# x2 as one product of 512 columns a tile, with the routing logits summed on the chip's other engines

### What is the reference?

```python
# attention: B, H, S, D = 4, 8, 768, 64; 4 sinks, window 128
scores = scale * np.matmul(q, k.transpose(0, 1, 3, 2))
scores = np.where(is_sink | in_window, scores, -1e9)
a = softmax(scores)
x = np.matmul(a, v)                      # -> (3072, 512)
# bilinear block: w1, w2 (512, 1024), w3 (1024, 1024), w_out (1024, 512)
x2 = ((x @ w1) * (x @ w2)) @ w3 @ w_out
# experts: w_gate (512, 8), w1[e] (512, 1024), w2[e] (1024, 512)
logits = x2 @ w_gate + modality_bias[modality_id]
e_idx = np.argmax(logits, axis=1)
gate_w = softmax(logits)[token, e_idx]
out = gate_w * (np.maximum(x2 @ w1[e_idx], 0) @ w2[e_idx])
```

### What does the change do?

- x2 of a tile is one product of 512 columns in one bank, 24 matmuls instead of 48. w_fold has no gate columns, and gate_T, gate_parts and gate_sum are gone.
- w_gate is transposed in DRAM, and each of its 8 columns is loaded as a row broadcast to all partitions. For the first 7 groups the logit of a token and an expert is the sum over 512 products of the x2 row and that row. For 6 of the 8 experts GpSimd multiplies and ScalarE sums (18 pairs of 128x512 a group, two product buffers); for the other two VectorE does both in one instruction (6 a group).
- The last group gets its logits on TensorE: 4 transposes and 4 small products a tile.
- route_choice and route_rank come in the middle of the next round instead of at the end of the same one, and the scatter follows them.
- GpSimd makes the low part of u for 4 of the 8 chunks. x_out has one buffer instead of two, x_in for the bilinear block one, v_nat two instead of three. The probabilities are normalised in place, and the score products read 200 columns instead of 204.

```diff
-            x_out = sb("x_out", [P, 2, DM], F32, early)
+            x_out = sb("x_out", [P, DM], F32, early)
...
+        products = [product_a[:, :], padding[:, 0:DM]]
+        gate_homes = [gate_rows[:, 0, :], gate_rows[:, 1, :], gate_rows[:, 2, :], gate_rows[:, 3, :], x_in[:, 1, 0:DM]]
+        slot_of = (0, 1, 2, 3, 4, 0, 1, 4)
+        by_product = [(e, j) for j in range(GT) for e in range(4)] + [(e, j) for e in (5, 6) for j in range(GT)]
...
+        POOL_LO = (2, 3, 5, 6)
...
-                sp.wait_ge(x_stored[t.par], 16 * t.half + 16)
-                if t.no >= 2:
-                    sp.wait_ge(xT_lo_done, t.no - 1)
-                sp.dma_start(x_in[:, t.par, 0:DM], x_mid[bass.ds(general * N + t.no * P, P), :])\
-                    .then_inc(x_loaded[t.par], 16)
+                sp.wait_ge(x_stored, 16 * t.no + 16)
+                if t.no >= 1:
+                    sp.wait_ge(xT_lo_done, t.no)
+                sp.dma_start(x_in[:, 0, 0:DM], x_mid[bass.ds(general * N + t.no * P, P), :])\
...
+            def load_gate(g, e):
+                if g == 0 and e < 4:
+                    sp.wait_ge(gate_in[GATE_TURNED], 16)
+                elif e in (5, 6):
+                    sp.wait_ge(product_done, product_no(g, e - 5, GT - 1) + 1)
+                elif e in (0, 1):
+                    sp.wait_ge(product_done, product_no(g - 1, e + 5, GT - 1) + 1)
+                elif e == 7:
+                    sp.wait_ge(logit_ve, vector_no(g, 4, GT - 1) + 1)
+                elif g > 0:
+                    sp.wait_ge(logit_ve, vector_no(g - 1, 7, GT - 1) + 1)
+                sp.dma_start(gate_homes[slot_of[e]], gate_T[e, :].partition_broadcast(P)).then_inc(gate_in[slot_of[e]], 16)
...
+            sp.dma_start(gate_T[:, :], w_gate.rearrange("d e -> e d"), allow_slow_non_contiguous=True).then_inc(gate_in[GATE_TURNED], 16)
...
+            def product(g, e, j):
+                n = product_no(g, e, j)
+                pool.wait_ge(x2_taken, GT * g + j + 1)
+                pool.wait_ge(gate_in[slot_of[e]], 16 * gate_loads(g, e))
+                if n >= 2:
+                    pool.wait_ge(logit_act, n - 1)
+                elif n == 1:
+                    pool.wait_ge(pad_first, 3 * 16)
+                pool.tensor_tensor(products[n % 2], rows_out[j][:, 0:DM], gate_homes[slot_of[e]], ALU.mult).then_inc(product_done, 1)
+            def mlp_uT(g, k):
+                pool.wait_ge(uT_hi_done, 8 * g + k + 1)
+                pool.tensor_tensor(uT_w[:, 1, k, :], ab[:, k % 2, :], uT_w[:, 0, k, :].bitcast(F32), ALU.subtract).then_inc(uT_lo_pool, 1)
...
+                next_tile(ta)
+                if g > 0:
+                    for e in range(4):
+                        product(g - 1, e, 2)
+                normalise(ta, 0)
+                normalise(ta, 1)
+                if g > 0:
+                    for j in range(GT):
+                        product(g - 1, 5, j)
+                next_tile(tb)
+                mlp_uT(g, 2)
+                if g > 0:
+                    for j in range(GT):
+                        product(g - 1, 6, j)
+                mlp_uT(g, 3)
+                normalise(tb, 0)
+                normalise(tb, 1)
+                mlp_uT(g, 5)
+                next_tile(tc)
+                mlp_uT(g, 6)
+                if g > 0:
+                    for j in range(GT):
                         send_row(group_tile(g - 1, j))
+                normalise(tc, 0)
+                normalise(tc, 1)
+                for j in range(2):
+                    for e in range(4):
+                        product(g, e, j)
+            g = GROUPS - 1
+            for e in range(4):
...
                     for c in range(2 * quarter, 2 * quarter + 2):
-                        mm = triple(pe, o[:, 0:n], uT_w[:, 0, c, j * P:(j + 1) * P], uT_w[:, 1, c, j * P:(j + 1) * P],
-                                    wf_hi[:, c, cols], wf_lo[:, c, cols], c == 0, c == KF - 1)
+                        mm = triple(pe, o[:, :], uT_w[:, 0, c, j * P:(j + 1) * P], uT_w[:, 1, c, j * P:(j + 1) * P],
+                                    wf_hi[:, c, :], wf_lo[:, c, :], c == 0, c == KF - 1)
...
-            def gate_T(j):
-                pe.wait_ge(wf_whole, j + 1)
-                pe.wait_ge(wg_taken, j)
+            def last_turned(j):
+                pe.wait_ge(x2_taken, GT * (GROUPS - 1) + j + 1)
+                pe.wait_ge(x_ready, x_done(TILES))
+                pe.wait_ge(x2T_taken, j)
                 for c in range(KD):
-                    mm = pe.transpose(misc[:, c * P:(c + 1) * P], wf_one[:, c * P:(c + 1) * P], ident[:, :])
-                mm.then_inc(wfT_full, 1)
-            def gate_parts(j):
+                    mm = pe.transpose(attn[:, c * P:(c + 1) * P], rows_out[j][:, c * P:(c + 1) * P], ident[:, :])
+                mm.then_inc(x2T_full, 1)
+            def last_gates(j):
                 pe.wait_ge(const_in, 16 * 3)
-                pe.wait_ge(wfT_taken, j + 1)
+                pe.wait_ge(rank_read, GROUPS - 1)
+                pe.wait_ge(x2T_taken, j + 1)
                 for c in range(KD):
-                    mm = pe.matmul(misc[32 * c:32 * c + E, 0:P], gate_sb[:, c, :], wfT_one[:, c, :], start=True, stop=True,
-                                   skip_group_check=True)
-                mm.then_inc(gparts_full, 1)
-            def gate_sum(j):
-                pe.wait_ge(tables_ready, 2)
-                pe.wait_ge(gparts_taken, j + 1)
-                pe.matmul(misc[:, 0:E], lg[:, 0:P], selector[:, :], start=True, stop=True).then_inc(wg_full, 1)
...
-                for quarter in range(4):
-                    mlp_x2(g, 0, 0, quarter)
-                    mlp_x2(g, 0, 1, quarter)
+                mlp_x2(g, 0, 0, 1, 2, 3)
+                if g == GROUPS - 2:
+                    count(first_full, GROUPS - 2)
                 attn_probsT(tc)
-                mlp_x2(g, 1, 0, 0, 1, 2, 3)
+                mlp_x2(g, 1, 0, 1)
                 attn_values(tc)
-                mlp_x2(g, 1, 1, 0, 1, 2, 3)
-                mlp_x2(g, 2, 0, 0, 1, 2, 3)
-                mlp_x2(g, 2, 1, 0, 1, 2, 3)
...
+            mlp_x2(g, 1, 0, 1)
+            last_turned(0)
+            mlp_x2(g, 1, 2, 3)
+            last_gates(0)
             unit_x(0)
             unit_x(1)
-            mlp_x2(g, 2, 0, 0, 1, 2, 3)
-            mlp_x2(g, 2, 1, 0, 1, 2, 3)
+            mlp_x2(g, 2, 0, 1)
+            last_turned(1)
+            mlp_x2(g, 2, 2, 3)
+            last_gates(1)
...
-                act.wait_ge(x2_full, 2 * t.no + half + 1)
-                copy(rows_out[j][:, cols], x2_bank(j, half)[:, 0:cols.stop - cols.start]).then_inc(x2_taken, 1)
...
+            def logit(g, e, j):
+                n = product_no(g, e, j)
+                act.wait_ge(product_done, n + 1)
+                act.wait_ge(logits_added, g)
+                p = products[n % 2]
+                act.activation(p, p, ACT.Copy, accum_out=logit_raw[:, j, e:e + 1]).then_inc(logit_act, 1)
...
+            def logit(g, e, j):
+                ve.wait_ge(x2_taken, GT * g + j + 1)
+                ve.wait_ge(gate_in[slot_of[e]], 16 * gate_loads(g, e))
+                ve.wait_ge(logit_ve, vector_no(g, e, j))
+                ve.wait_ge(logits_added, g)
+                ve.tensor_tensor_reduce(unread[:, :], rows_out[j][:, 0:DM], gate_homes[slot_of[e]], 1.0, 0.0, ALU.mult, ALU.add,
+                                        logit_raw[:, j, e:e + 1]).then_inc(logit_ve, 1)
...
+                if g > 0:
+                    route_choice(g - 1)
```

More of the change, by code:

```diff
@@ L68, in build @@
     routed = nc.dram_tensor("routed", (E * REGION + P, ROW), F32, kind="Internal").ap()
+    gate_T = nc.dram_tensor("gate_T", (E, DM), F32, kind="Internal").ap()
     ctx = ExitStack()
@@ L104, in build @@
             before_T = sb("before_T", [P, P], F32, early)
-            scores = sb("scores", [P, H, 2, BLK], F32, early)
-            probs = sb("probs", [P, H, P], F32, early)
+            scores = sb("scores", [P, H, SEEN], F32, early)
+            gate_rows = sb("gate_rows", [P, 4, DM], F32, early)
             sink_probs = sb("sink_probs", [P, 3, SINKS, H], F32, early)
@@ L411, in build @@
         g_pTs = before_probsT[:, :, :].rearrange(flat)[:, 0:S]
-        g_out_x = x_out[0:D, 1, 0:P]
+        g_out_x = x_out[0:D, 0:P]
         def general_rounds(eng, work, per_block=None):
@@ L677, in _, with load_next @@
             sp.dma_start(routed[PAD_ROW:PAD_ROW + P, :], padding[:, :]).then_inc(pad_first, 16)
-            for t in tiles[GT:]:
-                store_x(t)
-                load_x(t)
+            def load_next(t):
                 if t.no + 2 < TILES:
                     load_qk(tiles[t.no + 2])
-                    load_v(tiles[t.no + 2])
-                    if t.no + 2 > QB and (t.no + 2) % QB == 1:
-                        load_v_sinks(t.b + 1)
+                if t.no + 1 < TILES:
+                    load_v(tiles[t.no + 1])
+                if QB < t.no + 2 < TILES and (t.no + 2) % QB == 1:
```

(152 more changed lines are left out.)

441 lines of the change are left out of this document (203 added, 238 removed).

### Where does the old version spend its time?

One profiled execution on the slowest core, in us unless ns is written; L12 is line 12 of the kernel. 1 busy time (PEld: TensorE's weight loads), 2 busy tenths in 40 slices (PEclk: granted clock), 3 DMA queues, 4 the chain that ended last, 5 costly groups with the idle time before them and its releaser, 6 DMA issues.

```text
span 879.8 us, 22177 instructions
## 1 busy us (share of the span) xinstructions
PE 864.5 (98%) x7992; PEld 810.2 (92%) x7992; DVE 623.3 (71%) x1482; ACT 381.6 (43%) x925; POOL 178.3 (20%) x289
## 2 busy tenths in 40 slices
PE   7999999999999999999999999999999999999996
PEld 5788999999999999999999999999999999999994
DVE  6766876875876875875876873348877777777774
ACT  4556534333333343343442442243455555555555
POOL 2352212222212222212222221101100000000001
PEclk9999999999999999999999999999999999999999
DMA  8735623123123123033123021152561113511111
GB/s 232 211 121 161 225 61 97 48 84 103 32 85 109 47 86 108 26 91 104 56 82 92 30 81 61 37 193 61 160 225 48 48 48 108 178 48 48 48 49 37
DMA packets 94296, 82.86 MB, mean 94 GB/s; under 512 B 51070, under 2 KB 74112, under 8 KB 94208
## 3 DMA queue, kind: packets, MB, share of 16 engines
q1 hardware_dynamic: 89728, 68.02, 26.4%
q0 software_dynamic: 4192, 13.66, 4.2%
q10 hardware_dynamic: 288, 0.00, 0.0%
HBM read 56.18 MB, written 25.54 MB: 93 GB/s over the span
## 4 chain that ended last, share of the span: by engine, by line
PE 97%; DMA 1%; ACT 1%; DVE 0%; issue 0%; POOLq 0%; SPq 0%; ACTq 0%
PE acc_a L344 7%; PE acc_b L344 7%; PE acc_a L346 6%; PE acc_b L346 6%; PE acc_a L345 6%; PE acc_b L345 6%; PE misc L340 4%; PE misc L338 4%; PE misc L339 4%; PE s_even L1006 3%; PE acc_a L338 3%; PE acc_b L338 3%; PE acc_b L340 3%; PE acc_b L339 3%; PE attn L339 2%; PE attn L340 2%
## 5 line engine op out<-in xcount | busy, mean ns | idle before, releaser
L866 POOL TENSOR_TENSOR probs<-scores,row_inv 128x256 f32<-128x256 f32 x96 | 67.2, 720 | 278.3 <-DVE row_inv L1975 278.3
L1448 ACT ACTIVATE ew<-raw_e 128x1024 fp32r (+1 forms) x92 | 93.1, 1050 | 12.0 <-issue 10.9
L344 PE MATMUL acc_a<-xT_w,w 128*128 128x384 f32 x256 | 89.4, 349 | 0.0
L344 PE MATMUL acc_b<-xT_w,w 128*128 128x384 f32 x256 | 87.9, 343 | 0.0
L346 PE MATMUL acc_a<-xT_w,w 128*128 128x384 f32 x256 | 86.6, 338 | 0.0
L346 PE MATMUL acc_b<-xT_w,w 128*128 128x384 f32 x256 | 86.5, 338 | 0.0
L345 PE MATMUL acc_a<-xT_w,w 128*128 128x384 f32 x256 | 86.5, 338 | 0.0
L345 PE MATMUL acc_b<-xT_w,w 128*128 128x384 f32 x256 | 86.5, 338 | 0.0
L1474 ACT ACTIVATE scores<-scores,neg_max 128x136 f32<-128x136 f32 x192 | 75.9, 397 | 20.6 <-DVE neg_max L1965 20.6
L1448 ACT ACTIVATE uT_w<-ab 128x384 fp32r<-128x384 f32 x64 | 33.3, 520 | 92.5 <-DVE ab L2027 92.5
L942 POOL DMA_INDIRECT out<-row_out,ids_i x24 | 25.6, 1065 | 222.5 <-DVE row_out L2144 212.1
(11 more groups left out here) (393 smaller groups left out, 2911.2 us busy)
## 6 DMA issues: line engine op xcount, KB each, us to landing
raw_e<-in_moe_w SPq DMA_DIRECT2D x24, 512.0 KB, 7.9
raw<-in_moe_w SPq DMA_DIRECT2D x16, 512.0 KB, 6.2
x_in<-routed SPq DMA_DIRECT2D x100, 64.0 KB, 2.1
v_nat<-in_v SPq DMA_DIRECT2D x24, 256.0 KB, 3.0
x_mid<-x_out SPq DMA_DIRECT2D x24, 256.0 KB, 2.0
x_in<-x_mid SPq DMA_DIRECT2D x24, 256.0 KB, 2.8
q_nat<-in_q SPq DMA_DIRECT2D x80, 64.0 KB, 2.3
k_nat<-in_k SPq DMA_DIRECT2D x80, 64.0 KB, 2.0
```

The source lines that it names most:

```text
L344: pe.matmul(o, w_hi, x_hi, start=start, stop=False, skip_group_check=True)
L866: pool.tensor_tensor(probs[:, at, side * HALF:(side + 1) * HALF], scores[:, at, side, SINKS:], row_inv[:, at].unsqueeze(2).broadcast_to([P ...
L1448: return act.activation(o, i, ACT.Copy)
```

### How long did it take before?

| what | value |
|---|---|
| time, median of 3 runs | 882.41 us |
| span of the profiled execution | 879.8 us |
| TensorE matmul busy | 864.5 us, 98% |
| TensorE weight load busy | 810.2 us, 92% |
| VectorE busy | 623.3 us, 71% |
| ScalarE busy | 381.6 us, 43% |
| GpSimd busy | 178.3 us, 20% |
| chain that ended last | TensorE 97%, DMA 1%, ScalarE 1% |
| granted TensorE clock | 9 tenths or more in each of 40 slices |

### Did it help?

Change in run time: +10.1%.

The kernel after takes 970.02 us (median of 4 runs, 969.64 to 974.49), the kernel before 882.32 us (median of 4, 881.71 to 883.55). The ratio is 1.1007, with a 95% interval from 1.0991 to 1.1023: 88 us slower, where 10 us faster was forecast.

The account below looks back on a forecast made before the run. TensorE was taken to bound the kernel, busy for 98% of the span at full clock. Savings net of the last group's cost were 14 us, new waits gave back 4 us: 872 us forecast, between 865 and 881 us.

Parts of the forecast that it names:

- What leaves TensorE comes off the time, unless a new wait takes its place: Where the change acts: TensorE, busy for 98% of the span, bounds the kernel, so work removed there saves time.
- New waits: Mostly in the rounds and at the seam to the experts: waits give back 4 us in total.
- GpSimd's load: 18 products a group at 1.2 us each, 21 us a round; GpSimd busy for some 41 of 65 us.
- one buffer for x_out and x_in: x transfers in the rounds: a single buffer ties them to ScalarE's order, part of the 4 us of waits.
- The strongest way to the other side: GpSimd-ScalarE handshake holds up attention over 2 us in seven rounds, x transfers add as much: 888 us; slower had chance 0.10.
- x2: 576 pairs of half-width matmuls become whole ones: 5.8 us, plus about 2 us for gate columns, together 7.5 us off.
- The gate's part of the fold: Fold: gate_parts cost 0.5 us per two steps, transposes about the same, the sum less; 9 us off over eight rounds.
- The narrower scores: Score products: four columns fewer give under 1 us off.
- the last group's logits: Last group: transposes, small products and the switches cost about 3 us more.

### Why was the prediction wrong?

The time went up by 88 us where 10 us less was forecast, and three new waits make up nearly all of it: a DMA in pieces of 4 bytes that stalls the sync queue, a load of v that comes late, and GpSimd's products over 512 columns, which hold up VectorE. The measure is the start of the experts, at 597.4 us in the kernel before and at 684.2 us in the kernel after. Taken away one after another: with w_gate transposed on VectorE instead of by the DMA they start at 643.0 us (41.1 us earlier; the whole kernel goes from 970.02 to 929.71 us), with v loaded first as well at 625.1 us (17.9 us; 929.71 to 910.67 us), and with products of 32 columns instead of 512 as well at 593.0 us (32.1 us). Without all three the kernel is 4.4 us ahead of the kernel before at that point. The shares of the last two depend a little on the order: with the narrow products first they gave 27.7 us and the early v then 22.4 us.

- **"What leaves TensorE comes off the time, unless a new wait takes its place."** The kernel before was full at full clock; the condition is what decided. With the three causes taken away TensorE is full again, and a round is 0.8 us shorter than before (64.0 us instead of 64.8).

- **New waits were put at 4 us, from GpSimd's load and the buffers of x.** This is the step that failed: the three causes above came to 91 us. The largest wait came from a part that the prediction did not mention: one DMA of 16 KB, at the head of the same queue as 4 MB of padding and the next q, k and v. Behind it the padding transfers hold the sync engine for 38.8 us instead of 2.1 us. Put alone into the kernel before, at the same place, it brings that from 882.30 to 907.75 us, so it needs nothing else of the change to do harm; in the changed kernel it costs 40.3 us. It was not tried behind the padding. The Trainium skill, DMA: Bandwidth & Descriptors, "Rules for kernel authors", says that a strided last dimension makes one descriptor for each element and should be rearranged. The trace agrees as far as it shows it: packets under 512 bytes went from 51070 to 55174, 4104 more, when this DMA alone was added.

- **The buffer that was looked at was not the one that cost.** The prediction spoke of one buffer for x_out and x_in. The cost was in v, with two buffers instead of three, whose load stands behind the store of x and eight loads of q and k. With the DMA already replaced, TensorE waited 1.6 to 3.2 us for v in six places (14.2 us), and behind the three longest, 2.9 to 3.2 us, it ran for 3 to 4 us at the lower clock. Moving the load alone gave 19.0 us, and the mean granted clock of the execution went from 0.983 to 0.989. With the single x buffers kept and the three causes removed, TensorE had no wait of over 0.9 us in the rounds, so these buffers cost nothing visible there.

- **GpSimd's load was sized well, its effect was not.** A product took 1.26 to 1.35 us where 1.2 was forecast, and in rounds 2 and 3 of the kernel after GpSimd was busy for 44 us, where 41 was forecast. But the price was read as GpSimd's own time ahead of a normalisation. In fact VectorE is held up. The conversion of the values of the sink tokens (v_sink, 96x512, in every second round) takes 3.52 us instead of 0.42, and the subtraction behind it 1.64 us instead of 0.68; these 4.1 us are what TensorE then waits, 4.1 to 4.2 us. The mean low part of u on VectorE is 0.68 us with full products and 0.56 us with narrow ones. The conversion takes 1.21 us behind one GpSimd instruction, 3.52 us behind three in an unbroken row, and 4.78 us behind four, with ScalarE's sums cut to 32 columns; it ends 0.3 us after the last of them each time. The Trainium skill, SBUF — State Buffer, "Who interferes with whom", says that VectorE and GpSimd share a pair of ports under an exclusive lock, and that conversions and instructions with two inputs in SBUF can meet it; the trace agrees with the lock, and shows that the loser can wait for several instructions in a row and not for one. Of the 32.1 us, 23.8 lie in the three rounds with that conversion (71.3, 70.8 and 72.7 us with full products, 63.9, 63.6 and 63.6 with narrow ones), and 4.6 in the last group's stretch up to the experts. In these rounds TensorE's wait of 4.1 to 4.2 us is shown to come from VectorE; what GpSimd's own in-order time adds was not separated, as narrow products cut both.

- **The strongest way to the other side was named as the handshake of GpSimd and ScalarE, with the one-buffer transfers of x, at 888 us.** With ScalarE's sums cut to 32 columns and the products whole, the experts start at 627.0 us, against 625.1 us with both whole: the sums are free. That side was right in direction and wrong in mechanism and size.

- **x2: 7.5 us were expected (the two terms, 5.8 and 2, add up to 7.8), 5.5 us are there.** At full clock between 85 and 680 us the matmuls of 256 and 264 columns start 0.1201 and 0.1227 us apart on average in the kernel before, and those of 512 columns 0.2333 us in the kernel after; 576 times the difference of 0.0095 us is 5.5 us. The forecast took 0.226 us from the products of the experts, and did not look at the fold, where 512 columns already cost 0.2335 us. In the kernel after, 22 such steps in a row take 5.13 us:

```profile
267.44 0.40 PE L366 MATMUL misc<-w_fold,uT_w 128*128 128x512 f32 x1
...
272.57 0.40 PE L367 MATMUL misc<-w_fold,uT_w 128*128 128x512 f32 x1
```

- **The gate's part of the fold was to give 9 us and gave 0.6.** The last fold product starts at 87.21 us instead of 87.78. Some of the transposes and small products had filled time in which TensorE now waits for a bank (PSUM, where the sums are made) to be read. The bank is now read by VectorE itself, behind a row of instructions on the scores, where ScalarE had copied it out before (at 23.57 us):

```profile
29.23 0.68 DVE L2131 TENSOR_TENSOR w_fold<-acc_a,w_fold 128x512 fp32r<-128x512 f32 x1
...
30.06 0.77 PE L366 MATMUL acc_a<-w,w3T_even 128*128 128x512 f32 x1 [4.00 <-DVE w_fold L2131]
```

From 0 to 90 us TensorE was idle for 12.2 us instead of 7.2, at a mean granted clock of 0.98 instead of 1.00. So "what leaves TensorE comes off" failed here without any of the three causes: TensorE was not full in this stretch even in the kernel before, whose 98% is a mean over the whole.

- **The narrower scores (under 1 us off) and the last group's logits (3 us more) were not measured apart.** With the three causes removed, the stretch from the last group's first score to the experts is 118.9 us, against 118.0 us in the kernel before.

### What carries over to other kernels?

An engine that is 98% busy says what removed work may give, not what a change costs: each new instruction and DMA must be followed to the queue and the ports it shares. A DMA of 16 KB in pieces of 4 bytes stopped a queue for 39 us, and after a transpose on VectorE four DMAs in pieces of 128 bytes did the same work, with 1.1 us for the same padding behind them. What waits behind a DMA in its queue pays for it, so look there first; that the same DMA would be cheap at the end of a queue is likely, but was not run. When a buffer is taken away, find the transfer that refilled it, and put that ahead of issues that don't wait for the same thing; and when work moves to GpSimd, list what VectorE runs at that time, as an unbroken row of GpSimd instructions can hold one conversion for its whole length.

### What did the runs show of the hardware?

- A conversion of 96x512 on VectorE took 0.42 us alone, 1.21 us behind one GpSimd instruction of 1.0 us, 3.52 us behind an unbroken row of three and 4.78 us behind a row of four. VectorE's sum for a logit took 0.69 us in the mean beside narrow products and 0.93 us beside full ones.
- Behind the waits of 4.1 to 4.2 us TensorE's products of 384 columns started 0.32 us apart instead of 0.17, at the lower of its two clock levels. Waits of 2.6 to 3.4 us (for v) were followed by it as well, for 3 to 7 us; of the waits of 1.6 to 1.9 us most were not. In the kernel after the mean granted clock over the span was 0.963, and 0.76 from 135 to 200 us, a stretch that holds the wait of 26.3 us and what followed it.
- Behind one DMA of 4096 elements of 4 bytes, two transfers of 2 MB each held the sync engine for 38.8 us (33.6 us in the kernel before with this DMA alone) instead of 2.1 us. From 100 to 110 us the DMA engines were busy for 0.99 of the time and moved less than 1 GB/s.
- Products of 512 columns started 0.2333 us apart in the main loop and 0.227 us in the experts, both at full clock. What makes the difference was not looked into.
